# Block sums of the values: from a GpSimd adding tree over a second load to matmuls over the value rows

### Which function is being tuned?

```python
# q, k, v: (2, 8, 768, 64); block 32, window 16
k_sum = k.reshape(B, H, nb, block, D).max(axis=3)
v_sum = v.reshape(B, H, nb, block, D).mean(axis=3)
scores_l = scale * q @ k^T, kept where |pos_q - pos_k| < window
scores_s = scale * q @ k_sum^T + log(block)
a = softmax over concat([scores_l, scores_s])
attn = a @ concat([v, v_sum])
# then: theta = x @ w_theta, x*cos and x*sin mixed over tokens, a channel
# matmul with relu, and a gated unit with gelu, a norm and a token mix
```

### Which lines change?

The load of `v_t` and the tree are gone. For each tile and head TensorE multiplies the value rows (as the weights) with two columns of zeros and ones, which mark the two blocks of 32 among the 96 rows; the sums stand in PSUM with channels on the partitions, VectorE copies them to SBUF, and TensorE turns them in the next pair's first half. The window copy of the keys moves from VectorE to GpSimd. The value rows get four slots instead of two, and the order of the loads at the start is changed. The 24 block columns now stand behind the 96 window columns. In the cut below, address and mask changes are left out.

```diff
             load_k((0, 0, 0))
             load_q((0, 0, 0))
             sp.dma_start(mask[:, :], mask_d).then_inc(mask_in, 16)
-            load_vt((0, 0, 0))
+            load_k((1, 1, 0))
+            load_v(0)
             sp.dma_start(ident[:, :], ident_d).then_inc(ident_in, 16)
-            load_k((1, 1, 0))
-            load_v((0, 0, 0))
             load_q((1, 1, 0))
-            load_vt((1, 1, 0))
+            load_v(1)
...
-                    sp.wait_ge(tree_step, i * 5 + 6)
-                    load_vt((i + 3, 1 - s, None))
-                if more:
-                    if not (isinstance(i, int) and i == 0):
-                        sp.wait_ge(pv_done, i * 2)
-                    load_v((i + 1, 1 - s, None))
+                if more2:
+                    if i >= 2:
+                        sp.wait_ge(pv_done, i * 2 - 2)
+                    load_v(i + 2)
...
+            def windows(pair):            # on GpSimd, was on VectorE
+
+                i, s, m = pair
+                if i >= 2:
+                    pool.wait_ge(scores_done, i * 2 - 2)
+                pool.wait_ge(k_in[s], m * 16 + 16)
+                pool.tensor_copy(ks[s][:, :].rearrange("p (j c) -> p j c", j=QTILES)[:, :, 0:ROWS_V],
+                                bass.AP(kt[s][:, :].tensor, 0, [[KPAD, P], [QT, QTILES], [1, ROWS_V]])
+                                ).then_inc(windows_done, 1)
...
             def pair_step(pair, more, more2):     # GpSimd
                 i, s, m = pair
                 if more2:
                     spread_key_max((i + 2, s, m + 1))
-                    tree((i + 2, s, m + 1))
-                if more:
-                    spread_vmean(after(pair))
+                spread_vmean(pair)
+                pool.wait_ge(vmean_spread, i + 1)
+                if more2:
+                    windows((i + 2, s, m + 1))
                 lo("att", i, i, s)
...
+            def keep_sums(pair):          # VectorE
+
+                i, s, _ = pair
+                if i >= 2:
+                    dve.wait_ge(scores_done, i * 2)
+                dve.tensor_copy(vsum[s][:, :], block_sums(i)).then_inc(vsum_done, 1)
...
             def pair_step(pair, more, more2):     # VectorE
...
                 if more2:
                     key_max((i + 2, s, m + 1))
-                    windows((i + 2, s, m + 1))
                 if more:
                     dve.wait_ge(scores_done, i * 2 + 3)
                     if not first:
                         dve.wait_ge(turned_done, i * 2 - 1)
-                    mean(after(pair))
+                    mean(pair)
                     masked(after(pair), 0)
...
                 if more:
+                    keep_sums(after(pair))
                     masked(after(pair), 1)
...
-                if h == mean_half(i):             # end of query_key, TensorE
-                    pe.wait_ge(tree_step, i * 5 + 5)
-                    last = pe.transpose(scores(h, 0)[0:NBLK, 3 * P:4 * P], vsum[s][:, :], ident[:, :])
+                if h == 0 and i > 0:
+                    last = turn_sums(before(pair))
+                if h == 1 and i > 0:
+                    last = sum_blocks(pair)
                 last.then_inc(scores_done, 1)
+
+            def sum_blocks(pair):
+
+                i, _, _ = pair
+                v = vs[i % V_SLOTS]
+                pe.wait_ge(v_in[i % V_SLOTS], i // V_SLOTS * 16 + 16)
+                for j in range(QTILES):
+                    for r in range(2):
+                        last = pe.matmul(block_sums(i)[D * r:D * r + D, 2 * j:2 * j + 2],
+                                         v[0:ROWS_V, (j * 2 + r) * DV:(j * 2 + r) * DV + D],
+                                         mask[0:ROWS_V, 3 * COLS:3 * COLS + 2], start=True, stop=True)
+                return last
+
+            def turn_sums(pair):
+
+                i, s, _ = pair
+                pe.wait_ge(vsum_done, i + 1)
+                return pe.transpose(turned_sums(), vsum[s][:, :], ident[:, :])
...
             query_key((0, 0, 0), 0)
+            query_key((0, 0, 0), 1)
+            pe.wait_ge(mask_in, 16)
+            sum_blocks((0, 0, 0)).then_inc(first_summed, 1)
             pe.wait_ge(ident_in, 16)
-            query_key((0, 0, 0), 1)
```

More of the change, by code:

```diff
@@ L44 @@
 ROWS_V = 96
-COLS = SUMS + ROWS_V
+COLS = ROWS_V + SUMS
+V_SLOTS = 4
 DV = D + 1
@@ L84, with build @@
 J_OUT = J_SG + JOBS_SG
-def build(nc, q_t, k_t, v_win, v_t, w_att, w_tokr, w_toki, w_ch, w_in, w_sg, w_out, g_ln, b_sg,
+def build(nc, q_t, k_t, v_win, w_att, w_tokr, w_toki, w_ch, w_in, w_sg, w_out, g_ln, b_sg,
           ident_d, mask_d, out):
@@ L145, in build @@
         qs = [at(f"qs{s}", 106496 + 3072 * s, S) for s in range(2)]
[L146 to L154, removed]
-              for h in range(2)]
[L156 to L160, removed]
+        ks = [at(f"ks{s}", 112640 + 5760 * s, QTILES * COLS) for s in range(2)]
+        vs = [at(f"vs{s}", 124160 + 6240 * s, QTILES * 2 * DV) for s in range(V_SLOTS)]
+        vsum = [at(f"vsum{s}", 149120 + 96 * s, NBLK) for s in range(2)]
+        vmean = [at(f"vmean{s}", 149312 + 544 * s, 2 * DV) for s in range(2)]
+        probs = [at(f"probs{s}", 150400 + 5760 * s, QTILES * COLS) for s in range(2)]
+        pt = [[at(f"pt{h}{g}", 161920 + 3072 * h + 1536 * g, GROUP * P) for g in range(2)]
+              for h in range(2)]
+        mask = at("mask", 168064, 3 * COLS + 2)
+        negmax = [at(f"negmax{s}", 169536 + 64 * s, QTILES) for s in range(2)]
+        den = at("den", 169664, QTILES)
+        rden = at("rden", 169728, QTILES)
+        kmax = [at(f"kmax{s}", 169792 + 96 * s, NBLK) for s in range(2)]
         kt = [at(f"kt{s}", 196608 + 3200 * s, KPAD) for s in range(2)]
@@ L196, in build @@
         k_in = [sem(f"k_in{s}") for s in range(2)]
-        v_in = [sem(f"v_in{s}") for s in range(2)]
-        vt_in = [sem(f"vt_in{s}") for s in range(2)]
+        v_in = [sem(f"v_in{s}") for s in range(V_SLOTS)]
+        first_summed = sem("first_summed")
+        vsum_done = sem("vsum_done")
         vmean_spread = sem("vmean_spread")
@@ L206, in build @@
         windows_done = sem("windows_done")
-        tree_step = sem("tree_step")
         vmean_done = sem("vmean_done")
@@ L343, in bank_b, with block_sums, turned_sums @@
             return ps[:, BANKS_B[k], :]
-        def mean_half(i):
-            return 1 if isinstance(i, int) and i == 0 else 0
+        def block_sums(i):
+            return ps[:, 7, 0:NBLK] if i == 0 else scores(1, 0)[:, GROUP * COLS:GROUP * COLS + NBLK]
+        def turned_sums():
+            return scores(0, 0)[0:NBLK, 3 * P:4 * P]
         def after(pair):
@@ L412, in load_q, with load_v @@
                 load(qs[s][:, :], q_t, i, q_in[s])
[L414 to L420, removed]
+            def load_v(i):
+                load(vs[i % V_SLOTS][0:ROWS_V, :], v_win, i, v_in[i % V_SLOTS])
             load_k((0, 0, 0))
@@ L434, in _ @@
             load_w(w_att, 0, 0, 0, W_ATT)
-            sp.wait_ge(tree_step, 1)
-            load_vt((2, 0, 1))
             sp.wait_ge(scores_done, 2)
@@ L507, in lo @@
                 last.then_inc(w_lo, 1)
[L509 to L522, removed]
             def spread_key_max(pair):
@@ L529, in spread_key_max @@
                     pool.wait_ge(scores_done, i * 2 - 2)
-                pool.tensor_copy(ks[s][:, :].rearrange("p (j c) -> p j c", j=QTILES)[:, :, 0:NBLK],
+                pool.tensor_copy(ks[s][:, :].rearrange("p (j c) -> p j c", j=QTILES)[:, :, ROWS_V:COLS],
                                  kmax[s][:, :].unsqueeze(1).broadcast_to([P, QTILES, NBLK])
                                  ).then_inc(kmax_done, 1)
+            def windows(pair):
[6 more added lines that the diff above has]
+                                ).then_inc(windows_done, 1)
             def spread_vmean(pair):
                 i, s, _ = pair
+                pool.wait_ge(kmax_done, min(i + 3, PAIRS))
+                if i:
+                    pool.wait_ge(w_lo, i)
                 pool.wait_ge(vmean_done, i + 1)
[L538 to L541, removed]
+                if i >= V_SLOTS:
+                    pool.wait_ge(pv_done, (i - V_SLOTS + 1) * 2)
+                pool.tensor_copy(vs[i % V_SLOTS][ROWS_V:COLS, :].rearrange("p (j d) -> p j d", j=QTILES),
+                                 vmean[s][ROWS_V:COLS, :].unsqueeze(1).broadcast_to([NBLK, QTILES, 2 * DV])
                                  ).then_inc(vmean_spread, 1)
@@ L547, in _ @@
             pool.memset(consts[:, 1:2], 1e-6).then_inc(const_set, 1)
+            windows((0, 0, 0))
             spread_key_max((0, 0, 0))
-            tree((0, 0, 0))
+            windows((1, 1, 0))
             spread_key_max((1, 1, 0))
-            tree((1, 1, 0))
-            spread_vmean((0, 0, 0))
             def pair_step(pair, more, more2):
@@ L851, in key_max @@
                                   AX.X, ALU.max).then_inc(kmax_found, 1)
[L853 to L860, removed]
             def mean(pair):
@@ L868, in mean @@
```

(36 more changed lines are left out.)

### Where does the old version spend its time?

The page is one execution under the profiler, slowest core; times in us unless marked ns, Lnnn a source line. Parts: engine busy times, 40 slices in busy tenths (PEclk is TensorE's granted clock), DMA queues, the critical chain, the costliest instruction groups (busy, mean ns, idle before and its releaser), DMA issues.

```text
span 378.9 us, 6480 instructions
## 1 busy us (share of the span) xinstructions
PE 356.5 (94%) x2534; PEld 313.4 (83%) x2534; DVE 221.7 (59%) x460; ACT 165.7 (44%) x293; POOL 191.2 (50%) x146
## 2 busy tenths in 40 slices
PE   7398687999999999999999999999999999999996
PEld 3276476887799999999998888888888999998885
DVE  2789867699869999999632221110274935233222
ACT  1299879799993434541322335121255503011000
POOL 2799863599885400135329996550035675333000
PEclk9579989999999999999999999999999999999999
DMA  8979968600000000300302121430000010001222
GB/s 252 348 215 323 299 154 306 272 1 3 0 2 0 2 0 0 112 0 2 97 0 58 55 64 56 124 101 19 0 0 3 0 57 0 0 0 43 97 94 100
DMA packets 11436, 30.86 MB, mean 81 GB/s; under 512 B 1424, under 2 KB 2704, under 8 KB 10768
## 3 DMA queue, kind: packets, MB, share of 16 engines
q1 hardware_dynamic: 11408, 30.48, 25.2%
HBM read 27.33 MB, written 3.15 MB: 80 GB/s over the span
## 4 chain that ended last, share of the span: by engine, by line
PE 64%; DVE 15%; ACT 8%; DMA 6%; issue 4%; SPq 1%; POOL 1%; DVEq 0%; ACTq 0%; POOLq 0%
PE ps L1120 50%; PE ps L1259 3%; PE ps L1261 3%; PE ps L1260 3%; DMA kt<-k_t 3%; DMA vt<-v_t 3%; DVE resid L997 2%; DVE y L986 2%; DVE zr L981 1%; PE ps L1176 1%; ACT probs L659 1%; DVE zl L986 1%; ACT zi L713 1%; ACT ps L717 1%; PE ps L1157 1%
## 5 line engine op out<-in xcount | busy, mean ns | idle before, releaser
L659 ACT ACTIVATE probs<-probs,negmax 128x120 f32<-128x120 f32 x96 | 30.4, 394 | 14.6 <-DVE negmax L880 14.6
L639 POOL TENSOR_TENSOR vnl<-vraw,vnh x12 | 16.9, 1439 | 34.6 <-ACT vnh L827 34.6
L1120 PE MATMUL ps<-wsh,vnl 128*128 128x384 f32 (+1 forms) x96 | 32.1, 334 | 0.0
L1120 PE MATMUL ps<-wsh,vnh 128*128 128x384 f32 (+1 forms) x96 | 32.1, 334 | 0.0
L1120 PE MATMUL ps<-wsl,vnh 128*128 128x384 f32 (+1 forms) x96 | 32.1, 334 | 0.0
L997 DVE TENSOR_TENSOR resid<-resid,ps 128x384 f32<-128x384 f32 (+3 forms) x28 | 25.2, 950 | 6.7 <-PE ps L1261 6.7
L646 POOL TENSOR_TENSOR gl<-gated,gh 128x1536 fp32r<-128x1536 f32 x4 | 14.0, 3498 | 22.0 <-ACT gh L831 22.0
L1259 PE MATMUL ps<-w1h,x 128*128 128x384 f32 x72 | 24.1, 335 | 0.5 <-issue 0.5
L1259 PE MATMUL ps<-w0h,zh 128*128 128x384 f32 x72 | 24.2, 337 | 0.4 <-DVE t1l L1003 0.4
L831 ACT ACTIVATE gh<-gated 128x1536 fp32r<-128x1536 f32 x4 | 6.0, 1492 | 40.0 <-DVE gated L1103 40.0
L1073 DVE BATCH_NORM_STATS2 stats<-vraw 128x6 f32<-128x512 f32 x12 | 8.3, 690 | 25.8 <-ACT vraw L818 25.8
(11 more groups left out here) (158 smaller groups left out, 1136.8 us busy)
## 6 DMA issues: line engine op xcount, KB each, us to landing
vs<-v_win SPq DMA_DIRECT2D x8, 585.0 KB, 6.7
kt<-k_t SPq DMA_DIRECT2D x8, 400.0 KB, 7.0
qs<-q_t SPq DMA_DIRECT2D x8, 384.0 KB, 6.6
vt<-v_t SPq DMA_DIRECT2D x8, 384.0 KB, 6.8
out<-resid SPq DMA_DIRECT2D x12, 256.0 KB, 2.0
t<-w_tokr SPq DMA_DIRECT2D x2, 1152.0 KB, 9.6
raw<-w_sg SPq DMA_DIRECT2D x8, 288.0 KB, 2.8
raw_in<-w_in SPq DMA_DIRECT2D x8, 256.0 KB, 2.7
```

The source lines that it names most:

```text
L639: pool.tensor_tensor(rows(vnl[b], j, DM), rows(vraw[b], j, DM), rows(vnh[b], j, DM).bitcast(F32), ALU.subtract).then_inc(vnl_done, 1)
L659: last = act.activation(p, p, ACT.Exp, bias=negmax[s][:, j:j + 1], scale=-1.0)
L1120: last = pe.matmul(dst, a, b, start=n == 0, stop=n == len(every) - 1)
```

### How long did it take before?

| what | before |
|---|---|
| median of 3 runs | 381.32 us (380.49 to 382.58) |
| profiled execution: its own time, and the span of its profile | 380.71 us, 378.9 us |
| busy share of the span: TensorE, VectorE, ScalarE, GpSimd | 94%, 59%, 44%, 50% |
| mean granted TensorE clock | 0.977 |
| bytes moved in the whole kernel | 30.86 MB |
| loads a pair: value rows, keys, queries, values channels first | 585, 400, 384, 384 KB, and 128 KB of weights |
| first matmul of the stage after attention | 66.24 us |

### What did the forecast say?

Up to about 60 us, attention was taken as bound by what the loads deliver, TensorE and ScalarE close behind. Gains of 2.5 us at the start, 2 us over five pairs and 1 us at the end sum to 5.5: 375.8 us, 371.5 to 379.3.

### Faster or slower?

New time over old: 1.0154, so slower.

The kernel with the change took 386.95 us (median of 4 runs, 386.06 to 390.4) beside 381.95 us for the kernel before on the same chip: a ratio of 1.0154, 95% interval 1.01 to 1.0207. It is slower by about 5 us. Ratios and their intervals leave out executions in the chip's slower state and medians do not, so a ratio is not exactly the quotient of two medians. The profiled execution took 386.16 us, with a span of 384.4 us against 378.9 us before.

What follows compares the result with a forecast made beforehand.

Steps and rivals of the forecast that it cites:

- Pair 2's mark: Start of attention: pair 2's transpose of block sums about 2.5 us earlier, with only the third key load before it.
- pairs 2 to 7: Attention's middle: about 5.8 us a pair, TensorE-bound, against 6.23 us on average; 2 us less over five pairs.
- the last pairs: End of attention: a further 1 us less, given for overlap.
- The size of the sums: TensorE in attention: 24 more small matmuls a pair, estimated at 0.8 us from the weighting's 0.92 us.
- The base of 5.03 us a pair: Attention before the change: pairs 2 to 4 already went at 5.03 us each without waiting long for loads.
- The removed load: Second value load in attention: 8 times 384 KB gone, worth some 11 us of transfer, not all of it returning.
- The way to slower that was named: Early attention: TensorE's clock low two more pairs, some 11 us each instead of 6, ending near 386 us; slower 0.06.

### Why was the prediction wrong?

A gain of 5.5 us was forecast, from loads that bound attention, against a small price on TensorE. The measured outcome is a loss of 5 us, and its main cause is that price: 24 more matmuls a pair on TensorE, which with them has the most work of a pair, 6.0 us, while the load that went gave little. Put as dead work into the kernel before, with the load, the tree and the buffers as they were, they made it slower by 6.9 us (382.29 to 389.18); cut to two a pair in the kernel after, they gave back 7.2 us (386.95 to 379.75).

The forecast had three parts, measured at the transposes of the block sums, one a pair, which mark the pairs on TensorE. Pair 2's mark was to come 2.5 us earlier, pairs 2 to 7 were to take 2 us less, and the last pairs 1 us less. They came 0.30, 3.82 and 1.45 us later, 5.57 us in all.

**The size of the sums was wrong by half.** The forecast set 0.8 us a pair, from a row of the weighting with "x24" that takes 0.92 us, taken as 24 matmuls. The profile shows each of these float32 matmuls as two records, and that row is half a pair, 12 matmuls. The sums are 24 matmuls, 48 records, and take 1.50 us a pair at the full clock and 2.56 and 2.66 us in the first two pairs, where it was at half: 14.2 us in all against 6.4 forecast. Two streamed columns instead of 65 saved next to nothing: in the chain of waits 48 records of the sums in 1.50 us are 31 ns each, and 24 of the weighting in 0.85 us are 35. With 64 columns instead of 2 the sums of a pair took 1.55 us.

**The base of 5.03 us a pair was wrong too, and hid the first error.** It came from two pairs of the kernel before that had keys ready; TensorE's own work in a pair is 4.5 us (0.21, 0.54, 0.85, 0.78, 0.50, 0.85 and 0.78 us in the chain of the kernel after, for the transposes, the two weightings and the two halves of the scores). With 1.5 us of sums that makes 6.0, and the clean pair of the kernel after takes 6.00 us (47.35 to 53.35), close to the 5.8 forecast. On average, though, pairs 2 to 7 took 7.0 us in the profile; most of the excess is one stall of 2.46 us in the middle of a group of matmuls, and half clock after it. How much such stalls bring on average is not known: with dead matmuls in the first wait the kernel after was profiled in an execution without a stall over 0.42 us, its fastest (383.69 us, median 387.08). The kernel before, at 6.23 us on average, had time lost in waits that the sums could fill only in part.

**The start gained nothing.** The second value load and the tree no longer stand there, and pair 1's mark came 2.07 us earlier (15.75 instead of 17.82 us). But now the first sums stand there: they wait for the first value rows until 11.79 us, and with the next pair's they take 5.2 us of TensorE at half clock. So pair 2's mark, 2.5 us earlier in the forecast, came 0.30 us later.

**The last pairs gained nothing either.** The 1 us for overlap there was given without a row. From pair 7's mark to the next stage it took 1.45 us longer, and the last pair's sums, 1.52 us, stand on that way.

**The removed load was worth much less than its transfer time.** Some 11 us of transfer were set against the chain. With the sums cut to two a pair, so that the rest of the change acts nearly alone, the kernel was only 1.1% faster (379.75 us, interval from 2.5% faster to 0.4% slower). Key loads were on the chain again, and pairs took 5.92 us. With the window copy also back on VectorE, VectorE no longer waited for keys, and pairs still took 6.05 us, with VectorE busy for 27.82 of 30 us. So the loads, TensorE and VectorE are limits that lie close together here, and taking one away only brought out the next.

**The way to slower that was named came out near, at 386 us, by luck for the most part.** It said that the clock would stay low for two more pairs because the matmuls wait on value rows, at some 11 us a pair. The clock was low from about 12.0 to 25.7 us, but in the kernel before it had been low from 10.3 to 24.0 us, just as long; the pair at half clock took 8.94 us (15.75 to 24.69) instead of 6.57. What the low clock adds is that the first two pairs' sums take 5.2 us instead of 3.0. Nor is the wait all of the reason: with most of it filled by dead matmuls the clock fell as the sums began, and the time stayed (387.08 us). With each sum streaming 64 columns after the same wait it was back by 18 us, and pair 2's mark came 2.0 us earlier; the kernel took 385.77 us. So two-column sums are enough to keep the clock down there; they are not needed for it, since with two sums a pair, where TensorE waited more, it was low just as long (12.4 to 26.0 us) and the kernel took 379.75 us. That it can fall without any wait for data is shown where every sum was made twice (410.28 us): TensorE had no pause over 0.17 us from 12 to 72 us, and the clock fell in pair after pair.

### What carries over to other kernels?

Before moving work to an engine, add up that engine's steady work over one round with the new work in it, and do the same for the other engines; the round takes at least the largest of these sums, and removing a transfer gives only the distance to the next one. Take the price of a matmul from a row whose records, matmuls and time are all counted, not from its "x" alone. Here matmuls that each load weights for two streamed columns cost nearly as much as matmuls that stream thirty times as many (31 against 35 ns a record).

### What did the runs show of the hardware?

The granted clock fell to 0.50 (1.2 GHz) while TensorE was working without a pause: with every sum made twice, 48 matmuls a pair (96 records in 3.3 us, each streaming 2 columns), it went from 1.00 to 0.50 near their end and stayed there for over 6 us, with no wait over 0.17 us from 12 to 72 us. The Trainium skill, page "TensorE: Matmul & The Clock Gate", section "HAM oscillation — how this bites in real kernels", puts such falls down to idle gaps of the engine. The fall behind the 4.25 us wait for value rows in the kernel after agrees with that; the run with doubled sums had no such gap, and there the measurement decides. The section "What's actually happening" of the same page has the gate follow how busy TensorE has been, which leaves room for both.

TensorE also stalled inside groups of matmuls, for 2.46 us in the profile of the kernel after, 3.99 us in that with 64 columns and 1.68 us in that of the dead sums, with nothing but "issue" beside it; each of these profiles shows them at another place. The records of the queue that loads instructions, 16 KB at a time, show what comes before their end. From the page before, then the page after:

```profile
q8 instruction: 19, 0.31, 0.4%
```

```profile
q8 instruction: 22, 0.36, 0.4%
```

With 384 more matmul records (and as many weight loads) on TensorE there are three more of these transfers. In the kernel after one ran from 36.65 to 37.89 us, and the stall that began at 36.85 ended at 39.31, 1.42 us behind it. With 64 columns one ended at 36.07 and the stall at 37.59 us (1.52), with the dead sums at 40.06 and 41.48 (1.42). All 13 such pauses from 16 to 75 us, in seven of the eight profiles (the eighth has none there), ended 1.3 to 1.6 us after a transfer of this queue. The nearest reading is that TensorE waited there for its own instructions, so that sums written out as 24 matmuls a pair also cost code to load; no run tested it.
